# Linear attention and two MLPs in one launch: gates, keys and queries stored with 64 rows a head, and the work before the first chunk rearranged

## What was changed

The host lays out q, k and f with 64 rows a head, pads included (0, 0 and 30), so that one DMA of 128 partitions loads a tile. The fills of the three tiles' pads are gone. The first loads start with no wait and go chunk by chunk. ScalarE runs one sigmoid on a single column ahead of its wait for the fills. The clearing of qt and wide goes from VectorE to GpSimd.

```diff
@@ -46,7 +46,7 @@
 LATE = SLOTS - B * NCH
 LOOK = 2
 T_SAFE = 1e-12
-ZEROED = 15
+ZEROED = 11
 
 
 
@@ -257,18 +257,17 @@
             def unit1(unit):
                 load_w(unit, (in_unit(w_in, unit // 2), out_unit(w_out1, unit // 2))[unit % 2])
 
-            def load_pairs(tile, src, in_):
-                for par in range(2):
-                    sp.dma_start(tile[par * HALF:par * HALF + D], src[par]).then_inc(in_, 16)
+            def rows_of(src):
+                return src.rearrange("h r a t -> (h r) a t")
 
             def load_x(g, n):
-                load_pairs(xb[:, n % 2], f[g], x_in[n % 2])
+                sp.dma_start(xb[:, n % 2], rows_of(f[g])).then_inc(x_in[n % 2], 16)
 
             def load_k(g, n):
-                load_pairs(kb[:, n % 3], k[g], k_in[n % 3])
+                sp.dma_start(kb[:, n % 3], rows_of(k[g])).then_inc(k_in[n % 3], 16)
 
             def load_q(g, n):
-                load_pairs(qb[:, n % NCH], q[g], q_in[n % NCH])
+                sp.dma_start(qb[:, n % NCH], rows_of(q[g])).then_inc(q_in[n % NCH], 16)
 
             def load_v(g, n):
                 sp.dma_start(vb[:, n % 3], v[g]).then_inc(v_in[n % 3], 16)
@@ -303,11 +302,11 @@
                 load_unit(b, n)
 
 
-            for load, set_, count in ((load_x, zeroed, 1), (load_k, zeroed, 2), (load_q, pads_done, 1)):
-                sp.wait_ge(set_, count)
-                for n in range(2):
+            for n in range(2):
+                for load in (load_x, load_k, load_q):
                     load(n, n)
-            load_v(0, 0)
+                if n == 0:
+                    load_v(0, 0)
             run_a(sp, 4, 0, loads)
 
             for unit in range(SLOTS - LATE, SLOTS - LATE + STAGES):
@@ -318,11 +317,8 @@
                 with sp.Fori(0, NCH) as n:
                     g = b * NCH + n
                     sp.wait_ge(redo_free, g + 1)
-                    for par in range(2):
-                        rows = slice(par * HALF, par * HALF + D)
-                        sp.dma_start(xb[rows, 0], f[bass.ds(g, 1), par].squeeze(0)).then_inc(redo_in, 16)
-                        sp.dma_start(kb[rows, 0], k[bass.ds(g, 1), par].squeeze(0)).then_inc(redo_in, 16)
-                        sp.dma_start(qb[rows, 0], q[bass.ds(g, 1), par].squeeze(0)).then_inc(redo_in, 16)
+                    for tile, src in ((xb, f), (kb, k), (qb, q)):
+                        sp.dma_start(tile[:, 0], rows_of(src[bass.ds(g, 1)].squeeze(0))).then_inc(redo_in, 16)
                     sp.dma_start(vb[:, 0], v[bass.ds(g, 1)].squeeze(0)).then_inc(redo_in, 16)
 
             redo(sp, lambda: None, redo_loads)
@@ -350,9 +346,10 @@
 
         @block.gpsimd
         def _(pool):
-            pool.memset(qb[:, :, :, :], 0.0).then_inc(pads_done, 1)
             pool.memset(ident[:, :], 0.0).then_inc(const_done, 1)
             pool.memset(causal[:, :], 1.0).then_inc(const_done, 1)
+            pool.memset(qt[:, :, :, :], 0.0).then_inc(pads_done, 1)
+            pool.memset(wide[:, :, :], 0.0).then_inc(pads_done, 1)
 
             pool.memset(consts[:, 8:9], 0.0).then_inc(stored, 16)
             pool.wait_ge(const_done, 2)
@@ -400,7 +397,7 @@
             def gates(b, n):
 
                 g = b * NCH + n
-                act.wait_ge(x_in[n % 2], (b * (NCH // 2) + n // 2 + 1) * 32)
+                act.wait_ge(x_in[n % 2], (b * (NCH // 2) + n // 2 + 1) * 16)
                 wait(act, prefix_done, g)
                 act.activation(gate_rows[:, :, 1:C + 1], xb[:, n % 2, :, :], ACT.Sigmoid).then_inc(gates_done, 1)
 
@@ -455,14 +452,17 @@
                     if at := lag_a(b, n, lag):
                         do(*at)
 
+            act.wait_ge(zeroed, 1)
+            act.activation(consts[:, 14:15], consts[:, 13:14], ACT.Sigmoid)
             act.wait_ge(zeroed, ZEROED)
+            act.wait_ge(pads_done, 2)
             run_a(act, 5, 4, attention)
 
             def redo_chunks(b):
 
                 with act.Fori(0, NCH) as n:
                     g = b * NCH + n
-                    act.wait_ge(redo_in, (g + 1) * (16 * 7))
+                    act.wait_ge(redo_in, (g + 1) * (16 * 4))
                     act.activation(xb[:, 0], xb[:, 0], ACT.Sigmoid).then_inc(redo_f, 1)
                     with act.Fori(0, D) as e:
 
@@ -564,11 +564,9 @@
         @block.vector
         def _(dve):
 
-            dve.memset(xb[:, :, :, :], 30.0).then_inc(zeroed, 1)
-            dve.memset(kb[:, :, :, :], 0.0).then_inc(zeroed, 1)
-
+            dve.memset(consts[:, 13:14], 0.0).then_inc(zeroed, 1)
             dve.memset(gate[:, :], 0.0).then_inc(zeroed, 1)
-            for t in (first, last, wide, qt[:, :, 0, :], qt[:, :, 1, :]):
+            for t in (first, last):
                 dve.memset(t[:, :, :], 0.0).then_inc(zeroed, 1)
             dve.memset(halves, 0.0).then_inc(zeroed, 1)
             dve.memset(consts[:, 0:1], 0.5).then_inc(zeroed, 1)
@@ -579,7 +577,6 @@
             dve.memset(halves[HALF:P, 1:2], 1.0).then_inc(zeroed, 1)
             dve.memset(last[:, :, C:C + 1], 1.0).then_inc(zeroed, 1)
             dve.wait_ge(zeroed, ZEROED)
-            dve.wait_ge(pads_done, 1)
 
             def flat(tile):
                 return tile[:, :, :].rearrange("p a t -> p (a t)")
@@ -600,7 +597,7 @@
                 dve.wait_ge(suffix_done, g + 1)
                 wait(dve, prefix_done, g)
                 dve.reciprocal(first[:, :, 0], suffix[:, :, 0]).then_inc(first_done, 1)
-                dve.wait_ge(k_in[n % 3], (b * (NCH // 3) + n // 3 + 1) * 32)
+                dve.wait_ge(k_in[n % 3], (b * (NCH // 3) + n // 3 + 1) * 16)
                 dve.tensor_tensor(kb[:, n % 3], kb[:, n % 3], suffix[:, :, 1:C + 1], ALU.mult).then_inc(kdec_done, 1)
 
             def prefixes(b, n):
@@ -613,7 +610,7 @@
             def q_decayed(b, n):
 
                 g = b * NCH + n
-                dve.wait_ge(q_in[n % NCH], (b + 1) * 32)
+                dve.wait_ge(q_in[n % NCH], (b + 1) * 16)
                 dve.wait_ge(prefix_done, g + 1)
                 dve.tensor_tensor(qb[:, n % NCH], qb[:, n % NCH], prefix[:, :, 1:C + 1], ALU.mult).then_inc(qdec_done, 1)
 
@@ -946,15 +943,17 @@
     import concourse.bacc as bacc
     from concourse.bass_utils import run_bass_kernel_spmd
 
-    def by_chunk(x):
+    def by_chunk(x, pad):
 
         x = x.reshape(B, PAIRS, 2, NCH, C, D)
-        return np.ascontiguousarray(x.transpose(0, 3, 2, 5, 1, 4)).reshape(B * NCH, 2, D, PAIRS, C)
+        rows = np.full((B * NCH, 2, HALF, PAIRS, C), pad, np.float32)
+        rows[:, :, :D] = x.transpose(0, 3, 2, 5, 1, 4).reshape(B * NCH, 2, D, PAIRS, C)
+        return rows
 
     arrays = {
-        "q": by_chunk(inputs["q"]),
-        "k": by_chunk(inputs["k"]),
-        "f": by_chunk(inputs["f_logit"]),
+        "q": by_chunk(inputs["q"], 0.0),
+        "k": by_chunk(inputs["k"], 0.0),
+        "f": by_chunk(inputs["f_logit"], 30.0),
         "v": np.ascontiguousarray(inputs["v"].transpose(0, 2, 1, 3)).reshape(B * NCH, C, DM),
         "w_in": np.ascontiguousarray(inputs["moe_w_in"]),
         "w_out1": np.ascontiguousarray(inputs["moe_w_out"]),
```

## The computation

```python
# attention, B=4, H=8, S=768, D=48, for every batch and head
f = 1 / (1 + exp(-f_logit))
for t in range(S):
    state = f[t, :, None] * state + k[t, :, None] * v[t, None, :]
    y[t] = q[t] @ state
# x is y with the heads side by side: 3072 tokens x 384, fp32
h = x @ w_in                                  # 384 x 2048
x = (h * tanh(softplus(h))) @ w_out           # 2048 x 384
x = (sigmoid(x @ w_gate) * (x @ w_val)) @ w_out2   # d_ff 1536
```

## Where the time went without the edit

| what | value |
|---|---|
| median of 3 runs | 1042.11 us (1039.2 to 1042.64) |
| the profiled execution's own time | 1039.86 us, span 1037.9 us |
| granted TensorE clock, mean | 0.991 of full speed |
| TensorE matmul busy | 997.2 us, 96% of the span |
| VectorE, ScalarE, GpSimd busy | 534.7, 511.9, 133.3 us |
| chain that ended last | PE 86%, DVE 7%, issue 3%, ACT 2% |

### One profiled run, no edit

One profiled execution on the slowest core, in us unless ns is written; L12 is line 12 of the kernel. 1 busy time (PEld: TensorE's weight loads), 2 busy tenths in 40 slices (PEclk: granted clock), 3 DMA queues, 4 the chain that ended last, 5 costly groups with the idle time before them and its releaser, 6 DMA issues.

```text
span 1037.9 us, 14242 instructions
## 1 busy us (share of the span) xinstructions
PE 997.2 (96%) x4917; PEld 822.5 (79%) x4917; DVE 534.7 (52%) x753; ACT 511.9 (49%) x865; POOL 133.3 (13%) x146
## 2 busy tenths in 40 slices
PE   3999997999999999999999899999999999999997
PEld 3988986888877888778888688888888888888885
DVE  7999993666667666677777522222222222222221
ACT  3666664777778777777777412211312112212112
POOL 2223244000000000014555500000000000000000
PEclk9999998999999999999999999999999999999999
DMA  5555541000000000001111100000100000100001
GB/s 146 159 165 173 155 130 55 16 1 1 1 1 0 0 0 0 0 16 46 46 47 51 49 1 1 1 1 1 62 0 0 0 0 15 45 1 1 1 1 61
DMA packets 35338, 37.54 MB, mean 36 GB/s; under 512 B 4064, under 2 KB 26080, under 8 KB 35296
## 3 DMA queue, kind: packets, MB, share of 16 engines
q1 hardware_dynamic: 35296, 36.98, 11.9%
HBM read 32.24 MB, written 4.72 MB: 36 GB/s over the span
## 4 chain that ended last, share of the span: by engine, by line
PE 86%; DVE 7%; issue 3%; ACT 2%; DVEq 0%; DMA 0%; SPq 0%; ACTq 0%
PE banks L861 27%; PE banks L863 27%; PE banks L862 26%; PE banks L778 2%; DVE suffix L594 2%; PE banks L793 2%; DVE prefix L611 1%; PE banks L798 1%; DVE xlo L644 1%; PE banks L810 1%; PE banks L820 0%; DVE xlo L737 0%; PE banks L783 0%; DVE glo L729 0%; ACT sets L490 0%
## 5 line engine op out<-in xcount | busy, mean ns | idle before, releaser
L861 PE MATMUL banks<-xhi,whi 128*128 (+1 forms) x720 | 285.2, 396 | 4.1 <-DVE xlo L737 2.6
L863 PE MATMUL banks<-xhi,wlo 128*128 (+1 forms) x720 | 283.6, 394 | 0.0
L862 PE MATMUL banks<-xlo,whi 128*128 (+1 forms) x720 | 281.2, 391 | 0.0
L861 PE MATMUL banks<-ghi,whi 128*128 128x512 f32 x504 | 200.2, 397 | 7.8 <-DVE glo L729 7.5
L757 DVE TENSOR_TENSOR prod<-prod,banks 128x512 f32<-128x512 f32 x72 | 49.5, 687 | 290.4 <-PE banks L863 290.4
L863 PE MATMUL banks<-ghi,wlo 128*128 128x512 f32 x504 | 198.2, 393 | 0.0
L862 PE MATMUL banks<-glo,whi 128*128 128x512 f32 x504 | 197.0, 391 | 0.0
L861 PEld LDWEIGHTS banks<-xhi,whi 128*128 128x128 f32 x720 | 135.6, 188 | 33.8 <-DVE xlo L737 3.0
L863 PEld LDWEIGHTS banks<-xhi,wlo 128*128 128x128 f32 x720 | 135.5, 188 | 32.3
L862 PEld LDWEIGHTS banks<-xlo,whi 128*128 128x128 f32 x720 | 135.7, 188 | 30.9
L539 ACT ACTIVATE prod<-banks 128x512 f32<-128x512 f32 x72 | 43.1, 598 | 188.2 <-PE banks L863 188.2
(11 more groups left out here) (70 smaller groups left out, 953.9 us busy)
## 6 DMA issues: line engine op xcount, KB each, us to landing
raw<-w_out_dram SPq DMA_DIRECT2D x28, 192.0 KB, 2.4
xb<-f_dram SPq DMA_DIRECT2D x48, 96.0 KB, 2.4
kb<-k_dram SPq DMA_DIRECT2D x48, 96.0 KB, 2.3
qb<-q_dram SPq DMA_DIRECT2D x48, 96.0 KB, 2.2
vb<-v_dram SPq DMA_DIRECT2D x24, 192.0 KB, 2.4
out_dram<-rows_out SPq DMA_DIRECT2D x18, 256.0 KB, 2.1
raw<-w_in_dram SPq DMA_DIRECT2D x16, 192.0 KB, 2.6
raw<-w_gate_dram SPq DMA_DIRECT2D x12, 192.0 KB, 2.5
```

The costliest lines, as they stand in the source:

```text
L861: pe.matmul(ps, hi, xh, start=first, stop=False)
L862: pe.matmul(ps, hi, xl, start=False, stop=False)
L863: return pe.matmul(ps, lo, xh, start=False, stop=last)
```

## Expected

The prediction took the start to hang on VectorE's fills and the MLPs, untouched, to wait for the attention's end; a first sigmoid 3.4 us earlier shifts everything: 1042.1 - 3.4 = 1038.7 us, range 1034.5 to 1042.5.

## Timing with the edit

Run time stayed within half a per cent, down by 0.32%.

The kernel after takes 1036.87 us (median of 20 runs), the kernel before 1040.57 us (20 runs, the three known ones among them). The ratio is 0.9968, 95% interval [0.9955, 0.9981]: faster by 0.32%, or 3.7 us by the medians.

The account below looks back on a forecast made before the run.

Parts of the forecast that it names:

- The sum at the start: Before the first chunk: VectorE ready near 3.4 us, tile data at 3.6 to 3.9, first sigmoid near 3.8; 3.4 us saved.
- The table load: Before the first chunk on ScalarE: the 1.28 us load moves from 4.72 us to about 1.3 us and is hidden.
- The chunks: Cadence of the 24 chunks: five DMAs instead of eight bring nothing, as SyncE mostly waits for TensorE, 34.3 us at the value load.
- The extra bytes: Chunk loads: a third more bytes of q, k and f, at engines about half busy; no delay on the path expected.
- The way to a loss: Chunks: larger loads delay weights, GpSimd's splits hit more suffix scans, some 7 us lost, 1046 us; slower by over 0.3%: 0.11.
- All that follows hangs on it and should shift whole.: Everything after the first sigmoid, chunks and MLPs: comes earlier by the full 3.4 us saved at the start.
- The level of the forecast: Whole kernel: 1042.1 us less 3.4 us gives 1038.7 us; faster by over 0.3% had chance 0.55.

## Review

### Why the prediction was right, and where a step of it failed

**The cause.** The gain is the earlier start of the first chunk; neither the traces nor the runs show another source. The first sigmoid moved from 7.24 us, where VectorE's last fill released it, to 3.70 us, where its tile's landing did: 3.54 us, against 3.7 us measured between the medians (1040.57 and 1036.87 us, ratio 0.9968 [0.9955, 0.9981]). The interval is wide, 2.0 to 4.7 us, so that the two numbers are so close is partly luck; the cause is shown by the runs with parts of the change. With the new layout and the single loads alone, and the old fills and waits at the start, the kernel took 1041.96 us against 1042.09 before (ratio 0.9996 [0.998, 1.0012]) and its first sigmoid stayed at 7.24 us. With the loads cut in two again and the new start kept, the gain stayed (1038.44 us against the same 1042.09, ratio 0.9968 [0.9953, 0.9984]).

**The sum at the start was right.** The prediction had VectorE ready near 3.4 us (3.07 measured), the first tile's data at 3.6 to 3.9 us (it landed at 3.59) and the first sigmoid near 3.8 us (3.70). It named the tile's landing as the wait that ends last, and it is. The table load it put out of the way at about 1.3 us ran at 0.81; without the early sigmoid that calls for it, the load (1.28 us) stood behind the tile and the first chunk began at 4.93 us. The Trainium skill, page ScalarE: Activation LUTs, section What ACT_TABLE_LOAD costs, gives 1283 ns for the load, which the trace confirms; it adds a drain of about 1380 ns for every switch to a different set of functions, and this first load shows none: the sigmoid started 0.01 us behind the load's end and moved by 1.23 us in all.

**The chunks were rightly left out.** Fewer DMAs a chunk were to bring nothing, because SyncE waits for TensorE: its wait at the value load grew from 34.3 to 54.5 us, and from the fourth chunk's scores to the 24th's it took 122.45 us before, 122.31 after and 122.29 with the layout alone. The extra bytes (42.25 MB in place of 37.54) cost nothing there. At the start the loads did get slower: in the first 12 us the median time from issue to landing was 4.2 us for the gate tiles (256 KB a load), where it had been 2.4 (96 KB a load), but of these landings only the first stood in the chain of waits. The way to a loss, that more of VectorE's suffix scans would collide with GpSimd's weight splits, was not taken: their mean was 1477 ns before and 1478 after.

**The step that failed: "All that follows hangs on it and should shift whole."** The prediction had all that follows the first sigmoid come earlier by the same 3.4 us. It does only as long as TensorE's clock does the same in both kernels. In the profiled pair the lead shrank from 3.56 us at the first scores to 2.01 at the third and 1.51 at the first MLP matmul, and the last 1.5 us went at the start of the second MLP, where the kernel after ran at a granted clock of 0.50 (1.2 of 2.4 GHz) in 586 to 588 us; the two spans came out alike (1037.9 and 1038.1 us). TensorE comes to the first chunk idle, and its scores there took 3.40 to 3.75 us where later ones take 1.92 to 1.99; how soon that ends differs from profile to profile. The scores of the first three chunks took 3.40, 3.65 and 1.97 us before, 3.75, 3.75 and 1.99 after, 3.75, 2.39 and 3.78 with the layout alone, 3.75, 2.49 and 3.78 without the early table load, and 3.75, 1.97 and 1.97 with two loads a tile. With dummy matmuls, whose result nobody uses, ahead of the first chunk in both kernels, its scores took 1.97 us in both, and the lead was 3.86 us at the first scores, 3.86 at the third and 3.99 at the 21st: it does shift whole through the chunks, until a stretch at a granted clock of 0.50 took 1.3 us of it in one execution. The chunks' chain through VectorE takes nothing of it. The Trainium skill, page TensorE: Matmul & The Clock Gate, section Part 1: The HAM clock gate (the "warmup" mystery), has TensorE at 1.2 GHz when it comes from idling and calls the number of matmuls that run so at a kernel's start "run-variable". The traces agree: the second chunk's scores took 1.97 to 3.75 us in these five profiles, each of another kernel.

**The level of the forecast.** 1038.7 us was worked out from a base of 1042.11 us, the median of three runs; over 20 runs that base is 1040.57 us. The gain was forecast as 3.4 us and is 3.7; most of the 1.8 us between forecast and measured time is the base's.

What stays open is the share of the time that the low clock decides in a plain execution of either kernel: five profiles without dummy matmuls and three with them, each of another kernel, are too few for a mean. Open too is what each of the fills and waits taken out at the start was worth by itself; of the parts of the new start only the early table load was put back alone.

### What to carry to other kernels

What stands before the first useful instruction of a chain without slack is paid in full: here the head start of 3.86 us was still 3.99 us at the 21st chunk. Read from the timeline which wait ends last there, and look at what would end next once it is gone: in the kernel before the first tile had landed at 4.72 us, the table load ended at 6.00 and the last fill at 7.20, and the late table load, put back alone, cost 1.23 us at the first sigmoid. That each of the other parts alone would only have exposed the next is argued from the timeline and not shown. Fewer and wider DMAs brought nothing, as the queue's own view showed it waiting for an engine; the layout was worth it here only because it made the fills unnecessary. A few microseconds can't be judged on one pair of profiles when TensorE's clock differs between them: compare leads stage by stage, and the totals over many runs.

### What the runs showed of the hardware that was not expected

- Dummy matmuls ahead of the first chunk, which compute nothing that is used, made the kernel after faster by 3.6 to 4.9 us, an estimate from the ratios to the kernel before, each taken in its own round: 0.9921 [0.9898, 0.9944] with 24 dummies, 0.9933 [0.9918, 0.9948] with 19 and 0.9968 [0.9955, 0.9981] without. By the medians alone, which are of different rounds, it is 2 to 3 us (1033.78 and 1034.96 against 1036.87 us). The kernel before got faster too (1037.72 against 1042.33 us in the same round, ratio 0.9963 [0.9943, 0.9982]).
- The times of the kernel after lay closer together with 24 dummies: 1032.81 to 1035.23 us, against 1034.1 to 1045.89 without. But that is 6 runs against 20, and the kernel before with dummies still took 1036.12 to 1041.69 us over 8, so a smaller scatter is not shown.
- The first scores after idling take 3.4 to 3.8 us while the record of the granted clock still says 1.00 (10 to 14 us of the kernel after); in that stretch only the matmuls' own durations show the low pace.
- The clock can fall with hardly a pause before it: in the kernel after with 19 dummies TensorE had been idle for 0.64 us when the 21st chunk's scores took 3.65 us in place of 1.99, at a granted clock of 0.50 in 130 to 132 us.
- Two DMAs of 64 partitions (128 KB each) took 1.22 us to issue, one of 128 partitions (256 KB) 0.39 us, and 0.33 to 0.43 us in the rest of the start.
